# The last expert job's turned groups in the scores' banks, and another order of maxima and copies in jobs 1 and 2

## The diff under test

The groups of job 5 (`JOBS - 1`) are turned into banks 0 and 1, and both right after each other; the first waits for the third exponential and the second for the last. The values of jobs 4 and 5 go to `ps(4)` in place of `ps(7)`. On ScalarE both later exponentials of job 1 come before the copy of group (0, 0), and on VectorE the first two maxima of job 2 come before the copy of group (0, 1). Passes for the next batch's gates and the last batch's token weights move to other places. New waits keep banks 0 and 1 until ScalarE's copy of the group (5, 0) is done.

```diff
--- before.py
+++ after.py
@@ -110,6 +110,7 @@
 
 
 
+
 GROUPS = []
 for j in range(1, JOBS + 2):
     if j <= JOBS:
@@ -133,7 +134,14 @@
 
 def turn_pair(m, r):
 
+    if m == JOBS - 1:
+        return r
     return 3 if (m, r) == (0, 1) else 2
+
+
+def values_bank(m):
+
+    return 7 if m < JOBS - 2 else 4
 
 
 def softmax_order(k):
@@ -696,6 +704,8 @@
                         r, which = divmod(k, 2)
                         at, e = columns_of(m, which), 2 * (m % 2) + r
                         act.wait_ge(max_done, upto(it, JOBS * EXPS, m * EXPS + n + 1))
+                        if m == 2 and n == 1:
+                            act.wait_ge(pt_done, upto(it, NG, group(0, 1) + 1))
                         nc.scalar.activation(prob[:, m % 2, r, at], bank[r][:, at], ACT.Exp, bias=nmax[:, m, k:k + 1],
                                              accum_out=den[:, m // 2, which, e:e + 1]).then_inc(exp_done, 1)
 
@@ -730,6 +740,10 @@
                                                                              ED ** -0.5 if m < 2 else 1.0).then_inc(ring_hi, 1)
                     if n == FIRST_QK + 1 and 1 <= it < B - 1:
                         grow(it + 1, 2)
+                    if it < 1 and n == FIRST_QK + 2:
+                        shrink_pair(1, 1)
+                    if it < 1 and n == FIRST_QK + 3:
+                        grow_pair(1, 1)
 
                 def copy_turned(m):
                     act.wait_ge(pt_done, upto(it, NG, group(m, 0) + 1))
@@ -748,17 +762,16 @@
                         exps(j, range(0, 2))
                     if it > B - 2 and j == JOBS:
                         z_hi(0, 0)
-                    if 1 <= j <= JOBS:
+                    if 2 <= j <= JOBS:
                         copy_turned(j - 1)
                     if 1 <= j < JOBS:
                         exps(j, range(2, EXPS))
+                    if j == 1:
+                        copy_turned(0)
                     if j >= 3 and j % 2 == 1:
                         copy_portion((j - 3) // 2)
                     if it < 1:
-                        if j == 1:
-                            shrink_pair(1, 1)
-                        elif j == 2:
-                            grow_pair(1, 1)
+                        if j == 2:
                             shrink_pair(1, 2)
                         elif j == 3:
                             grow_pair(1, 2)
@@ -766,15 +779,17 @@
                             shrink_pair(1, 3)
                         elif j == 5:
                             grow_pair(1, 3)
-                    elif 1 <= it < B - 1 and j == 1:
+                    elif 1 <= it < B - 1 and j == 2:
                         shrink_pair(it + 1, 3)
-                    elif 1 <= it < B - 1 and j == 2:
+                    elif 1 <= it < B - 1 and j == 3:
                         grow_pair(it + 1, 3)
                     if j == JOBS + 1 and it < B - 2:
                         exp_gates(it + 2)
                     if it > B - 2:
-                        if j < 2 * TOKENS_FIRST - 1:
-                            token_weights(j)
+                        if j < 1:
+                            token_weights(0)
+                        elif 2 <= j < 2 * TOKENS_FIRST:
+                            token_weights(j - 1)
                         if j == JOBS + 1:
                             split_outputs(0)
                             token_weights(2 * TOKENS_FIRST - 1)
@@ -987,8 +1002,8 @@
                             worst_sum(0)
                             scale_first_k(2)
                         elif c == NT - 2:
-                            clamp_gates(1, 0)
-                            clamp_gates(1, 1)
+                            for p in range(PAIRS):
+                                clamp_gates(1, p)
                     elif it < B - 1:
                         if c in (1, 2):
                             scan(it + 1, 0, c - 1)
@@ -1016,14 +1031,11 @@
                     dve.wait_ge(ring_hi, upto(it, SPLIT, n + 1))
                     lo(xT_l[:, :, n * P:(n + 1) * P], ps(n % 4)[:, 0:D].rearrange("p (c t) -> p c t", c=NC),
                        xT_h[:, :, n * P:(n + 1) * P], ring_free)
-                if it < 1:
-                    clamp_gates(1, 2)
-                    clamp_gates(1, 3)
                 for i in range(NT):
                     dve.wait_ge(ring_done, upto(it, RING, FIRST_V + i + 1))
                     nc.vector.tensor_copy(Vm[:, i, :], ps((FIRST_V + i) % 4)[:, 0:E * ED + E]).then_inc(ring_free, 1)
-                    if it < 1 and i in (3, 5):
-                        scan(it + 1, i // 4)
+                    if it < 1 and i in (3, 4):
+                        scan(it + 1, i - 3)
                     elif 1 <= it < B - 1 and i == 1:
                         scan(it + 1, 1, 1)
                     elif 1 <= it < B - 1 and i == 3:
@@ -1063,8 +1075,8 @@
                 after(nc.vector.reciprocal(rt[:, 0, :, 1:2], rt[:, 0, :, 0:1]))
                 after(nc.vector.tensor_tensor(wroute[:, :, :], rt[:, 1, :, :], rt[:, 0, :, 1:2].broadcast_to([P, NT, E]), ALU.mult))
 
-                def row_max(m):
-                    for n in range(EXPS):
+                def row_max(m, some=range(EXPS)):
+                    for n in some:
                         k = softmax_order(n)
                         r, which = divmod(k, 2)
                         if r == 0:
@@ -1116,22 +1128,26 @@
                     for w, i in enumerate(TILES[tp]):
                         nc.vector.tensor_tensor(
                             OT[:, bass.ds(it, 1), :].rearrange("p b (a t) -> p (b a) t", a=2)[:, :, i * P:(i + 1) * P],
-                            ps(7)[:, w * 2 * P:(w + 1) * 2 * P].rearrange("p (a t) -> p a t", a=2),
+                            ps(values_bank(2 * tp))[:, w * 2 * P:(w + 1) * 2 * P].rearrange("p (a t) -> p a t", a=2),
                             portion[:, w, :, :], ALU.mult).then_inc(ot_done, 1)
 
                 for j in range(JOBS + 2):
                     if 1 <= j < JOBS:
-                        row_max(j)
+                        row_max(j, range(2 if j == 2 else 0, EXPS))
                     if j == (5 if it < 1 else 4) and it < B - 1:
                         worst_sum(it + 1)
                     if it > B - 2 and j == JOBS:
                         z_lo(0, 0)
                     if j >= 2 and j % 2 == 0:
                         portions((j - 2) // 2)
+                    if it < 1 and j == 1:
+                        scan(1, 3, 0)
+                    if j == 1:
+                        row_max(2, range(0, 2))
                     if 1 <= j <= JOBS:
                         copy_turned(j - 1)
-                    if it < 1 and j in (1, 2):
-                        scan(1, 3, j - 1)
+                    if it < 1 and j == 2:
+                        scan(1, 3, 1)
                     if j == JOBS + 1:
                         if it < B - 2:
                             for p in range(PAIRS):
@@ -1351,9 +1367,9 @@
                     return nc.tensor.transpose(dst, src[own], ident[own, own])
 
                 def turn_probs(m, r):
-                    if r == 0 and m == JOBS - 1:
-                        pe.wait_ge(exp_done, upto(it, JOBS * EXPS, JOBS * EXPS))
-                    if r == 1 and m >= 1:
+                    if m == JOBS - 1:
+                        pe.wait_ge(exp_done, upto(it, JOBS * EXPS, JOBS * EXPS - 1 + r))
+                    elif r == 1 and m >= 1:
                         pe.wait_ge(pt_copied[1], upto(it, JOBS, m + 1))
                     elif m == 1:
                         pe.wait_ge(pt_copied[1], upto(it, JOBS, 1))
@@ -1380,7 +1396,7 @@
                 def weigh_values(m):
 
                     a = m % 2
-                    if a == 0 and m >= 2:
+                    if a == 0 and 2 <= m < JOBS - 2:
                         pe.wait_ge(ot_done, upto(it, NT, NT + m))
                     for by in range(2):
                         pe.wait_ge(pt_copied[by], upto(it, JOBS, m + 1))
@@ -1389,7 +1405,7 @@
                         at = slice((2 * which + a) * P, (2 * which + a + 1) * P)
                         for r in range(2):
                             e = 2 * a + r
-                            mm = nc.tensor.matmul(ps(7)[64 * r:64 * r + 64, at], Vm[:, s, e * ED:(e + 1) * ED],
+                            mm = nc.tensor.matmul(ps(values_bank(m))[64 * r:64 * r + 64, at], Vm[:, s, e * ED:(e + 1) * ED],
                                                   probT[:, m % 2, r, n * P:(n + 1) * P], start=s == 0,
                                                   stop=s == tiles_of(m)[which])
                     mm.then_inc(av_done, 1)
@@ -1440,22 +1456,25 @@
                 for j in range(1, JOBS + 2):
                     if j < JOBS:
                         expert_scores(j)
-                    if j == JOBS + 1:
-                        if it < B - 1:
-                            scores(it + 1, 0, range(0, H // 2))
```

(8 more changed lines are left out.)

## The program it belongs to

```python
# 1: gated linear recurrence, for each of 8 heads of 48 channels
state = f[t] * state + k[t] v[t]^T ;  y[t] = q[t] @ state
# 2: four attention experts of width 64, causal, two chosen for each token
s = scale * (x @ wq[e]) @ (x @ wk[e]).T, masked above the diagonal
a = exp(s - max(s)) / (sum + 1e-9)
out += chosen[e] * w[e] * (a @ (x @ wv[e]) @ wo[e])
# 3: mixing of tokens and channels
theta = x @ w_theta
u = x + w_tok_r @ (x * cos(theta)) + w_tok_i @ (x * sin(theta))
result = u + max(u @ w_ch, 0)
```

## Where the time went without the edit

| | us |
|---|---|
| median of three runs | 587.57 |
| the profiled execution, its own time | 587.03 |
| its span in the profile | 585.3 |
| TensorE matmul busy | 546.2 (93%) |
| TensorE weight load busy | 511.0 (87%) |
| VectorE busy | 371.7 (63%) |
| ScalarE busy | 298.9 (51%) |
| GpSimd busy | 131.6 (22%) |
| chain that ended last | PE 80%, DVE 9%, ACT 6%, issue 2% |

### One profiled run, no edit

The page is one execution under the profiler, slowest core; times in us unless marked ns, Lnnn a source line. Parts: engine busy times, 40 slices in busy tenths (PEclk is TensorE's granted clock), DMA queues, the critical chain, the costliest instruction groups (busy, mean ns, idle before and its releaser), DMA issues.

```text
span 585.3 us, 13946 instructions
## 1 busy us (share of the span) xinstructions
PE 546.2 (93%) x5916; PEld 511.0 (87%) x5916; DVE 371.7 (63%) x672; ACT 298.9 (51%) x599; POOL 131.6 (22%) x88
## 2 busy tenths in 40 slices
PE   0999988999889998899999899999999999999997
PEld 0789777998778897789987799999999999999997
DVE  3978888678778687755767667554345634354324
ACT  5768687665857548732568565223332424133311
POOL 2012044045500014300033138212210222013110
PEclk9999999999999999999999999999999999999999
DMA  8938012062210340000800000011000100010002
GB/s 290 337 116 295 2 37 75 3 226 84 72 29 3 115 185 1 2 2 8 319 2 2 1 1 1 1 41 41 2 0 28 55 0 1 9 63 12 2 0 82
DMA packets 17969, 37.24 MB, mean 64 GB/s; under 512 B 2160, under 2 KB 10608, under 8 KB 17392
## 3 DMA queue, kind: packets, MB, share of 16 engines
q1 hardware_dynamic: 17904, 36.32, 17.8%
HBM read 31.46 MB, written 4.72 MB: 62 GB/s over the span
## 4 chain that ended last, share of the span: by engine, by line
PE 80%; DVE 9%; ACT 6%; issue 2%; DMA 1%; SPq 1%; DVEq 0%; ACTq 0%
PE bank L1188 18%; PE bank L1189 18%; PE bank L1190 17%; ACT prob L699 4%; PE bank L1325 4%; PE bank L1392 4%; PE bank L1286 3%; PE bank L1351 3%; PE bank L1206 3%; PE bank L1282 2%; DVE probT L1094 2%; PE bank L1267 2%; PE bank L1253 2%; DMA OT<-w_theta 1%; PE bank L1483 1%
## 5 line engine op out<-in xcount | busy, mean ns | idle before, releaser
L1188 PE MATMUL bank<-z_h,wt_h 128*128 128x384 f32 x288 | 97.8, 339 | 0.0
L1189 PE MATMUL bank<-z_l,wt_h 128*128 128x384 f32 x288 | 97.4, 338 | 0.0
L1190 PE MATMUL bank<-z_h,wt_l 128*128 128x384 f32 x288 | 96.5, 335 | 0.0
L699 ACT ACTIVATE prob<-bank,nmax 128x384 f32<-128x384 f32 (+5 forms) x96 | 60.0, 634 | 22.1 <-DVE nmax L1074 22.1
L505 POOL TENSOR_TENSOR trig<-trig,x 128x768 f32<-128x768 f32 x18 | 33.5, 1863 | 152.0 <-ACT trig L615 92.6
L1074 DVE TENSOR_REDUCE nmax<-bank 128x1 f32<-128x384 f32 (+5 forms) x96 | 54.9, 616 | 9.6 <-ACT prob L699 6.1
L927 DVE TENSOR_SCALAR turns<-bank 128x384 int32<-128x384 f32 x22 | 12.2, 556 | 72.9 <-PE bank L1190 72.9
L1188 PEld LDWEIGHTS bank<-z_h,wt_h 128*128 128x128 f32 x288 | 54.0, 188 | 0.6 <-issue 0.2
L1189 PEld LDWEIGHTS bank<-z_l,wt_h 128*128 128x128 f32 x288 | 54.1, 188 | 0.0
L1190 PEld LDWEIGHTS bank<-z_h,wt_l 128*128 128x128 f32 x288 | 54.0, 188 | 0.0
L803 ACT CAST uT_h<-bank 128x384 fp32r<-128x384 f32 x24 | 11.5, 478 | 81.0 <-PE bank L1483 81.0
(11 more groups left out here) (177 smaller groups left out, 1411.6 us busy)
## 6 DMA issues: line engine op xcount, KB each, us to landing
V<-v SPq DMA_DIRECT2D x4, 1152.0 KB, 11.4
gate<-fT SPq DMA_DIRECT2D x12, 384.0 KB, 3.2
q<-qT SPq DMA_DIRECT2D x12, 384.0 KB, 6.6
k<-kT SPq DMA_DIRECT2D x12, 384.0 KB, 7.4
wt_raw<-w_tok SPq DMA_DIRECT2D x6, 768.0 KB, 9.6
out<-x SPq DMA_DIRECT2D x24, 192.0 KB, 1.9
gate<-fT SPq DMA_DIRECT2D x3, 512.0 KB, 5.1
q<-qT SPq DMA_DIRECT2D x3, 512.0 KB, 9.4
```

The lines of the kernel that those rows point to most:

```text
L699: nc.scalar.activation(prob[:, m % 2, r, at], bank[r][:, at], ACT.Exp, bias=nmax[:, m, k:k + 1], accum_out=den[:, m // 2, which, e:e + 1]) ...
L1188: nc.tensor.matmul(o, a_h, b_h, start=start, stop=False)
L1189: nc.tensor.matmul(o, a_h, b_l, start=False, stop=False)
L1190: return nc.tensor.matmul(o, a_l, b_h, start=False, stop=stop)
```

## A guess before measuring

In the expert stages TensorE, working in program order, idles for exponentials (9.6 us) and VectorE's copy (5.1 us). Gains of 4.2 + 3.4 - 1.0 = 6.6 us give 581.0 us, range 578.8 to 584.8 us.

## Measured

The edit saved 1.1% of the run time.

| | before | after |
|---|---|---|
| median, us | 587.58 (4 runs) | 581.89 (4 runs, 581.34 to 582.23) |
| span of the profiled execution, us | 585.3 | 579.6 |

The ratio is 0.9894, with a 95% interval of 0.9868 to 0.9919: 5.7 us faster. The forecast was 581.0 us in a range from 578.8 to 584.8, so the time lies in it, 0.9 us above the likeliest case.

What follows compares the result with a forecast made beforehand.

Steps and rivals of the forecast that it cites:

- The banks remove the wait for VectorE's copy: Last jobs of each batch: TensorE turns job 5's groups during VectorE's copy; about 1.05 us per batch, 4.2 us in all.
- Jobs 1 and 2 give 0.85 us in each batch: Job 2's first exponential starts at 150.4 instead of 151.26, shifting the cycle behind it; 0.85 us x 4 = 3.4 us.
- Off for moved passes: About 1.0 us deducted: more ScalarE work between batch 0's projections, a token-weight pass nearer the last batch's first mix.
- The price named for the slower side: ScalarE's moved passes delay batch 0's projections and last batch's first mix several microseconds, ending near 589 us; slower: chance 0.03.

## Afterwards

### Why the prediction was right, and where its sum was off

The main cause of the 5.7 us is idle time of TensorE that ended: its 5.1 us of waits for VectorE's copy of a turned group are gone, and its waits for exponentials fell from 9.6 to 5.5 us, while its busy time stayed (546.2 and 546.9 us). Two new waits of 1.5 and 0.6 us took part of it back. The new banks alone made the kernel 3.3 us faster, the new order with the moved passes alone 3.8 us.

**The banks remove the wait for VectorE's copy, 1.05 us for each batch, 4.2 us.** The mechanism is right: TensorE turns three groups in a row in 1.70 us and begins the values right after the copy. With the banks alone the kernel took 584.2 us for 587.5, so 3.3 us, not 4.2. The term was mis-sized in batch 0. With the whole change batches 1 and 2 gave 1.22 and 1.08 us, and with the banks alone batch 3 gave 1.2; batch 0 gave 0.06 us, because there VectorE, not TensorE, ends the last jobs. Its `spread`, VectorE's layout of the experts' shares that TensorE turns next, took 1.96 us beside a GpSimd multiplication (0.69 us elsewhere). Its last clamp of the next gates stood behind a gate transfer of 3.16 us that starts when that multiplication ends, and the outputs stood behind the clamp. The trace before showed it: a spread of 1.95 us, and the copy of the last group followed without a printed wait, where batch 1's waited 1.40 us for TensorE. The prediction costed batch 2 alone and multiplied by four. With the gates grown a job earlier the spread took 0.69 us, batch 0's last jobs gave 1.21 us and the kernel took 580.8 us in place of 581.9. With GpSimd merely held until the spread was done, the spread took 0.69 us as well, but the transfer came later and the outputs with it (100.38 for 99.01 us): the spread and the transfer have to move together.

**Jobs 1 and 2 give 0.85 us in each batch, 3.4 us, by the new order of maxima and copies.** Right, and sized well in three batches (0.87, 0.86 and 0.83 us); batch 0 gave 1.54. The order, with the moved passes and without the banks, brought the kernel to 583.78 us, 3.8 us faster. The two engines' parts are unequal. With VectorE's order put back the kernel took 584.94 us and job 2's first exponential again came 4.44 us after job 1's (3.55 with the change); with ScalarE's order put back it took 583.12 us. In batches 1 to 3 nothing is left of the gain without VectorE's order, and about half of it (0.45 to 0.47 us in each) without ScalarE's. So nothing is gained without the maxima ahead of the copy, and ScalarE's copy behind its exponentials, which gives TensorE its bank earlier, adds the other half. That batch 0 gave more is put down to gate passes that moved out of its jobs: there 0.83 us is left without VectorE's order. No run tested the moved passes alone.

**Off for moved passes, 1.0 us: ScalarE's more work in batch 0's projections and a token-weight pass near the last batch's first mixing product.** The second half was right and too small. The last batch lost 1.54 us in a wait for `z_l`, the low part of x for the first mixing product. 0.5 us of it is the later high part, which ScalarE makes behind the moved pass, and 1.0 us was not thought of: the pass also starts GpSimd's subtraction, and beside it VectorE's took 2.01 in place of 0.95 us. With GpSimd held back until `z_l` was done the wait was 0.5 us; with the pass moved behind the last copy it was gone and the kernel took 580.37 us. The first half named the wrong engine. ScalarE's passes held nothing up in batch 0's projections. VectorE's four clamps, moved together to just before them, did so in seven of nine traces: when GpSimd began its subtraction among them they took 3.78 us or more in place of 2.20, and batch 0 lost 0.44 to 0.55 us. The trace of the change itself is one of the two that escaped it. No run of the changed kernel moved the clamps back.

**The sum, 6.6 us, for 5.7 measured.** In the traces the banks' term is 3.6 us (batch 3 taken from the banks alone) for 4.2, the order's 4.1 for 3.4, and the loss 1.5 for 1.0. The first two errors cancel, which is luck: batch 0 gave nothing at its end and 0.7 us more than its share at its start. The separate gains, 3.3 and 3.8 us, sum to 7.1. They are not independent: the earlier TensorE reaches the mixing, the longer it waits for `z_l` (0.3 us with the order alone, 1.54 with both). The price named for the slower side, several microseconds, was never near.

The Trainium skill's page "SBUF — State Buffer", section "Who interferes with whom", says that a VectorE instruction with two SBUF inputs and a GpSimd instruction that reads SBUF share one port pair, and that the later one blocks until the first is done. Both cases here agree: GpSimd's subtraction ends at 324.57 + 1.82 = 326.39 us and `z_l` at 327.21, 0.82 us later; GpSimd's multiplication ends at 95.27 and the spread at 95.82, 0.55 us later, each a little under the instruction's own length (0.95 and 0.69 us) and not a share of both. VectorE's copy of a turned group out of a bank kept its 1.08 us beside GpSimd.

With both mends, the pass behind the last copy and the gates grown a job earlier, the kernel took 579.06 us, 8.7 us below the kernel before.

### What to carry to other kernels

A wait that a trace shows four times, once for each pass of a loop, is worth its length only in the passes where that engine still ends the stage once the wait is gone: look in each pass for the next thing in line, above all in the first and the last, which carry extra work. When a pass is moved, follow what it releases as well as what it delays: the ScalarE pass cost 0.5 us by its own place and 1.0 us by the GpSimd work that it set going beside VectorE. Two gains that pull the same engine forward should be summed against the next producer that it will meet.

### What the runs showed of the hardware

A VectorE tensor_tensor with both inputs in SBUF grew by most of what was left of the GpSimd tensor_tensor that had begun before it: from 0.95 to 2.01 us with 1.19 us left, and from 0.69 to 1.96 us with 1.41 us left. It was back to 0.95 and 0.69 us when GpSimd's instructions were moved. In the profile this is no idle time; the instruction itself is longer. A VectorE tensor_scalar in place (a clamp, 128x768) grew in the same way, from 0.61 to 2.19 us, when a GpSimd tensor_tensor of 1.85 us began just before it. VectorE's copy out of a bank kept its 1.08 us. The same was hidden in the kernel before, in batch 0, where the spread took 1.95 us and TensorE was ready only 0.1 us after it.
